# A second scan replaced by a reciprocal, constants and f moved between engines, identity products dropped

**Profile.** One profiled execution on the slowest core, in us unless ns is written; L12 is line 12 of the kernel. 1 busy time (PEld: TensorE's weight loads), 2 busy tenths in 40 slices (PEclk: granted clock), 3 DMA queues, 4 the chain that ended last, 5 costly groups with the idle time before them and its releaser, 6 DMA issues.

```text
span 876.4 us, 15638 instructions
## 1 busy us (share of the span) xinstructions
PE 812.8 (93%) x5704; PEld 786.5 (90%) x5704; DVE 514.0 (59%) x1088; ACT 448.0 (51%) x816; POOL 96.2 (11%) x116
## 2 busy tenths in 40 slices
PE   5999999667669999999999999999999999999995
PEld 4887878556569999999999999999999999999994
DVE  6999999677632662564266256436615633661662
ACT  2454545334452872593286258328626832862542
POOL 1211112000030002011100201100020120001001
PEclk9999999767779999999999999999999999999998
DMA  8986769950056171443417135341713524160000
GB/s 217 258 223 195 216 203 292 198 105 0 1 119 176 49 144 55 145 81 81 141 41 142 54 144 91 80 151 25 138 54 144 100 74 158 21 132 28 1 1 28
DMA packets 27799, 98.65 MB, mean 113 GB/s; under 512 B 4400, under 2 KB 7472, under 8 KB 25840
## 3 DMA queue, kind: packets, MB, share of 16 engines
q0 software_dynamic: 8480, 40.90, 22.2%
q1 hardware_dynamic: 12656, 46.75, 16.7%
q10 hardware_dynamic: 6624, 10.49, 4.4%
HBM read 88.68 MB, written 9.44 MB: 112 GB/s over the span
## 4 chain that ended last, share of the span: by engine, by line
PE 77%; DVE 15%; issue 4%; ACT 1%; POOL 1%; DMA 1%; DVEq 0%; SPq 0%; ACTq 0%; POOLq 0%
PE ps L1371 23%; PE ps L1372 23%; PE ps L1373 23%; DVE after L912 3%; PE ps L1296 2%; DVE kt L927 2%; DVE b L918 1%; DVE at L952 1%; DVE qt L926 1%; PE ps L1245 1%; PE ps L1217 1%; PE ps L1366 1%; PE ps L1211 1%; PE ps L1204 1%; PE ps L1223 1%
## 5 line engine op out<-in xcount | busy, mean ns | idle before, releaser
L1371 PE MATMUL ps<-m_hi,w_hi 128*128 128x384 f32 x384 | 130.8, 341 | 0.2 <-DVE m_lo L1166 0.2
L1373 PE MATMUL ps<-w_hi,h_lo 128*128 128x384 f32 x384 | 129.7, 338 | 0.0
L1372 PE MATMUL ps<-w_lo,h_hi 128*128 128x384 f32 x384 | 129.3, 337 | 0.0
L1372 PE MATMUL ps<-m_lo,w_hi 128*128 128x384 f32 x384 | 129.1, 336 | 0.0
L1373 PE MATMUL ps<-m_hi,w_lo 128*128 128x384 f32 x384 | 129.0, 336 | 0.0
L1371 PE MATMUL ps<-w_hi,h_hi 128*128 128x384 f32 x384 | 128.8, 335 | 0.0
L1153 DVE SCALAR_TENSOR_TENSOR h_lo<-ps,h_hi 128x384 fp32r<-128x384 f32 x64 | 35.7, 558 | 153.6 <-ACT h_hi L771 153.6
L771 ACT ACTIVATE h_hi<-ps 128x384 fp32r<-128x384 f32 x64 | 31.5, 492 | 147.1 <-PE ps L1373 147.1
L1173 DVE TENSOR_TENSOR h_lo<-turn,h_hi 128x384 fp32r<-128x384 f32 x128 | 70.9, 554 | 57.6 <-ACT h_hi L794 57.6
L804 ACT ACTIVATE turn<-ps,quarter 128x384 f32<-128x384 f32 x128 | 73.8, 577 | 46.2 <-PE ps L1373 46.2
L798 ACT ACTIVATE turn<-turn 128x384 f32<-128x384 f32 x128 | 67.5, 527 | 42.5 <-DVE turn L1183 42.5
(11 more groups left out here) (238 smaller groups left out, 1552.2 us busy)
## 6 DMA issues: line engine op xcount, KB each, us to landing
w_lo<-in_w_dram POOLq DMA_DIRECT2D x16, 1536.0 KB, 11.1
w_raw<-in_w_dram SPq DMA_DIRECT2D x14, 1536.0 KB, 7.0
zqk<-in_zqk_dram SPq DMA_DIRECT2D x42, 192.0 KB, 3.5
w_raw<-in_wfirst_dram SPq DMA_DIRECT2D x24, 256.0 KB, 4.0
w_lo<-in_wfirst_dram POOLq DMA_DIRECT2D x2, 3072.0 KB, 18.5
vin<-in_vpad_dram ACTq DMA_DIRECT2D x22, 256.0 KB, 4.1
x_rows<-y ACTq DMA_DIRECT2D x24, 192.0 KB, 3.4
zqk<-in_zqk_dram SPq DMA_DIRECT2D x42, 96.0 KB, 3.4
```

The source lines that it names most:

```text
L1371: nc.tensor.matmul(out, w[0], x[0], start=first, stop=False)
L1372: nc.tensor.matmul(out, w[0], x[1], start=False, stop=False)
L1373: return nc.tensor.matmul(out, w[1], x[0], start=False, stop=last)
```

**Old kernel.**

- Median of 3 runs: 877.53 us (877.0 to 877.65)
- The profiled execution's own time: 878.09 us
- Its span: 876.4 us
- Busy, whole span: PE, DVE, ACT, POOL: 812.8, 514.0, 448.0, 96.2 us

**Computes.**

```python
f = 1.0 / (1.0 + np.exp(-f_logit))
for t in range(S):
    state = f[:, :, t, :, None] * state + np.einsum('bhd,bhe->bhde', k[:, :, t], v[:, :, t])
    y[:, :, t] = np.einsum('bhd,bhde->bhe', q[:, :, t], state)
x = y of all heads, as rows of tokens
# each expert takes the N // E tokens with the largest logits x @ w_gate, in order of the logit
out[mask] = np.maximum(x[mask] @ w1[e], 0.0) @ w2[e]      # for every expert e
h = out @ w_in
return (h * np.cos(h)) @ w_out
```

**Modification.** f is made by ScalarE, right behind the tanh, in place of GpSimd. The scan backwards has max with 1e-20 in place of adding zero, and b is its reciprocal, 128x512; the second scan, the total's clamp and its reciprocal are gone, and GpSimd copies the total. Both sets of routing constants are made by GpSimd during chunks 3 to 9. There are no identity products in the chunks any more, and more of them ahead of the experts. The rows of the tokens' places are taken apart with rounding, the one-hot comparison has bf16 inputs, and the last two slots of the last expert are interleaved. The loads of the first two gate logits change order.

```diff
-    FILL = 4
+    FILL = 0
...
-    WARM = 10
+    WARM = 16
+    WARM_TOKENS = 4
...
-            f_tokens = f[:, 1:1 + NP * (C + 1)].rearrange("p (j t) -> p j t", t=C + 1)[:, :, 0:C]
-            pool.wait_ge(scans_ready, 1)
...
+            made_steps = [0]
+
+            def made(ins):
+                made_steps[0] += 1
+                ins.then_inc(levels_made, 1)
+                pool.wait_ge(levels_made, made_steps[0])
+
+            def next_constants():
+                made(nc.gpsimd.tensor_scalar(power_i[:], levf[:], float(127 - 2 - 16), float(1 << 23), ALU.add, ALU.mult))
...
+            def levels():
+                pool.wait_ge(ready, 1)
+                made(nc.gpsimd.tensor_copy(partf[:], part[:]))
+                made(nc.gpsimd.tensor_scalar(grpf[:], partf[:], 1.0 / LEVELS, (LEVELS - 1) / (2.0 * LEVELS), ALU.mult, ALU.subtract))
...
             for n in range(NT):
-                pool.wait_ge(tanh_done, n + 1)
-                if n >= 1:
-                    pool.wait_ge(b_done, n)
-                nc.gpsimd.tensor_scalar(f_tokens, zqk[:, n % SLOTS, 0], 0.5, 0.5, ALU.mult, ALU.add).then_inc(f_done, 1)
-                if n == SLOTS:
+                pool.wait_ge(after_done, n + 1)
+                if n % NC == 0 and n > 0:
+                    pool.wait_ge(lowest_done, n // NC + 1)
+                nc.gpsimd.tensor_copy(total[:, n % NC], after[:, :, 0]).then_inc(total_kept, 1)
+                if n == 3:
                     route_constants()
+                if n == 5:
+                    levels()
+                if n == 7:
+                    coarse_constants()
+                if n == 9:
+                    next_constants()
...
                 nc.scalar.activation(z, z, ACT.Tanh, scale=0.5).then_inc(tanh_done, 1)
+                n = bi * NC + c
+                if isinstance(n, int) and n == 0:
+                    act.wait_ge(scans_ready, 1)
+                else:
+                    act.wait_ge(after_done, n)
+                act.wait_ge(tanh_done, n + 1)
+                nc.scalar.activation(f_tokens, z, ACT.Copy, bias=0.5, scale=0.5).then_inc(f_done, 1)
...
-            nc.vector.memset(seed[:, :, 0:C], 0.0)
+            nc.vector.memset(seed[:, :, 0:C], LEAST)
             nc.vector.memset(seed[:, :, C:C + 1], 1.0).then_inc(scans_ready, 1)
-            nc.vector.memset(over[:], 0.0).then_inc(scans_ready, 1)
...
                 dve.wait_ge(f_done, n + 1)
                 if not start:
                     dve.wait_ge(kt_done, n)
-                nc.vector.tensor_tensor_scan(flat(after)[:, ::-1], f[:, 1:][:, ::-1], seeds[:, ::-1], 0.0, ALU.mult, ALU.add).then_inc(after_done, 1)
+                    dve.wait_ge(total_kept, n)
+                nc.vector.tensor_tensor_scan(flat(after)[:, ::-1], f[:, 1:][:, ::-1], seeds[:, ::-1], 0.0, ALU.mult, ALU.max).then_inc(after_done, 1)
                 dve.wait_ge(after_done, n + 1)
-                nc.vector.tensor_scalar(total[:, c], after[:, :, 0], LEAST, None, ALU.max).then_inc(over_done, 1)
-                dve.wait_ge(over_done, 2 * n + 1)
-                nc.vector.reciprocal(over[:, :, 0], total[:, c]).then_inc(over_done, 1)
-                dve.wait_ge(over_done, 2 * n + 2)
-                nc.vector.tensor_tensor_scan(flat(b), f[:, 0:NP * (C + 1)], flat(over), 0.0, ALU.mult, ALU.add).then_inc(b_done, 1)
+                nc.vector.reciprocal(b[:], after[:, :, 1:C + 1]).then_inc(b_done, 1)
 
             def scaled(bi, c):
 
                 dve.wait_ge(qk_loaded[c % SLOTS], bi * (32 * NC // SLOTS) + 32 * (c // SLOTS + 1))
                 dve.wait_ge(b_done, n + 1)
 
-                nc.vector.tensor_tensor(qt[:, c % 2, :, :], zqk[:, c % SLOTS, 1], b[:, :, 1:C + 1], ALU.mult).then_inc(qt_done, 1)
+                nc.vector.tensor_tensor(qt[:, c % 2, :, :], zqk[:, c % SLOTS, 1], b[:], ALU.mult).then_inc(qt_done, 1)
...
-                        route_constants()
...
-            next_constants()
...
-            then(nc.vector.tensor_copy(pos_i[:], pos[:]))
-            nc.vector.tensor_single_scalar(hl_i[:, 0, :], pos_i[:], 7, ALU.logical_shift_right)
-            then(nc.vector.tensor_single_scalar(hl_i[:, 1, :], pos_i[:], P - 1, ALU.bitwise_and))
-            nc.vector.tensor_copy(hl[:], hl_i[:]).then_inc(hl_set, 1)
-            dve.wait_ge(hl_set, 1)
-
-            nc.vector.tensor_tensor(ohh1[:], tile_no[:, None, :].to_broadcast([P, NT, NT]), hl[:, 0, :, None].to_broadcast([P, NT, NT]), ALU.is_equal).then_inc(ohh1_set, 1)
+            then(nc.vector.tensor_scalar(first_row[:], pos[:], (P - 1) / 2.0, P * ROUND, ALU.subtract, ALU.add))
+            nc.vector.scalar_tensor_tensor(lane[:], first_row[:], P * ROUND, pos[:], ALU.subtract, ALU.subtract).then_inc(lane_set, 1)
+            dve.wait_ge(lane_set, 1)
+            nc.vector.tensor_scalar(first_row[:], first_row[:], P * ROUND, None, ALU.subtract).then_inc(first_row_set, 1)
+            dve.wait_ge(first_row_set, 1)
+
+            nc.vector.tensor_tensor(ohh1[:], tile_row[:, None, :].to_broadcast([P, NT, NT]), first_row[:, :, None].to_broadcast([P, NT, NT]), ALU.is_equal).then_inc(ohh1_set, 1)
             dve.wait_ge(ohh1_set, 1)
-            nc.vector.tensor_tensor(ohh[:, :, 0, :], ohh1[:], tile_no[:, :, None].to_broadcast([P, NT, NT]), ALU.mult).then_inc(ohh_tile_set, 1)
+            nc.vector.tensor_tensor(ohh[:, :, 0, :], ohh1[:], tile_row[:, :, None].to_broadcast([P, NT, NT]), ALU.mult).then_inc(ohh_tile_set, 1)
             for part_no in range(OH_PARTS):
                 tiles = slice(part_no * NT // OH_PARTS, (part_no + 1) * NT // OH_PARTS)
                 shape = [P, NT // OH_PARTS, P]
-                nc.vector.tensor_tensor(ohl[:, tiles, :], irow[:, None, :].to_broadcast(shape), hl[:, 1, tiles, None].to_broadcast(shape), ALU.is_equal).then_inc(ohl_set, 1)
+                nc.vector.tensor_tensor(ohl[:, tiles, :], lanes[:, None, :].to_broadcast(shape), lane[:, tiles, None].to_broadcast(shape), ALU.is_equal).then_inc(ohl_set, 1)
             dve.wait_ge(idx_sum, 1)
-            then(nc.vector.tensor_copy(idxf[:], idx_ps[:, NT:2 * NT]))
-            then(nc.vector.scalar_tensor_tensor(idxf[:], idx_ps[:, 0:NT], float(P), idxf[:], ALU.mult, ALU.add))
-            nc.vector.tensor_copy(idx[:], idxf[:]).then_inc(idx_set, 1)
+            with nc.allow_low_precision("sums of a tile's first row and a lane are whole numbers under N"):
+                nc.vector.tensor_reduce(idx[:], idx_ps.rearrange("p (a i) -> p i a", a=2), AX.X, ALU.add).then_inc(idx_set, 1)
...
-            def outputs(n, c, keep_busy):
-
-                if keep_busy:
-                    for i in range(FILL):
-                        nc.tensor.matmul(pt[:, 0:P], ident[:], ident[:], start=True, stop=True)
+            def inside(n, c):
+
                 pe.wait_ge(at_done, 2 * n + 2)
                 if not isinstance(n, int) or n >= 1:
                     pe.wait_ge(yT_copied, n)
                     for a in range(2):
                         i = nc.tensor.matmul(py[DP * a:DP * (a + 1), j * C:(j + 1) * C], vin[:, c % SLOTS, 2 * j + a, :], at[:, a, j, :],
                                              start=(j == 0), stop=(c == 0), skip_group_check=True)
+                return i
+
+            def earlier(n, c, i):
...
-                        outputs(n - 1, (c - 1) % NC, True)
+                        i = inside(n - 1, (c - 1) % NC)
+                        if not (last and c == NC - 1):
+                            earlier(n - 1, (c - 1) % NC, i)
...
+                    if last and c == NC - 1:
+                        earlier(n - 1, c - 1, None)
...
+                    if older:
+                        for i in range(FILL):
+                            nc.tensor.matmul(pt[:, 0:P], ident[:], ident[:], start=True, stop=True)
...
+                if t > 0:
+                    for i in range(WARM_TOKENS):
+                        nc.tensor.matmul(acc[0][:, 0:P], ident[:], ident[:], start=True, stop=True)
                 for d in range(KD):
                     m = nc.tensor.transpose(xt_first[d][:, t * P:(t + 1) * P], xg[:, t, d * P:(d + 1) * P], ident[:])
                     if t == TT - 1:
                         m.then_inc(xt_turned, 1)
+
+            for i in range(WARM_TOKENS):
+                nc.tensor.matmul(acc[0][:, 0:P], ident[:], ident[:], start=True, stop=True)
...
+                    if last and j >= M2 - 2:
+                        if j == M2 - 1:
+                            slot(M1 + j - 1)
+                            tokens_out(j - 1, 0)
+                            tokens_out(j - 1, 1)
+                            slot(M1 + j)
+                            tokens_out(j, 0)
+                            tokens_out(j - 1, 2)
+                            tokens_out(j, 1)
+                            tokens_out(j, 2).then_inc(consumed, 2)
```

(123 more changed lines are left out.)

**Outcome.** The changed kernel takes 912.75 us (907.71 to 916.67, 4 runs, two near 908 and two near 916) against 877.36 us before (877.0 to 877.65, 4 runs): a ratio of 1.04, 95% interval 1.0334 to 1.0467, slower. The profiled execution took 909.02 us, its span is 907.3 us.

The account below looks back on a forecast made before the run. The prediction took the attention's chain of waits through VectorE, at first TensorE, as the bound: about 21 us over 23 steps, 4.0 from search constants, about 3 from the first set, another 3 elsewhere; about 31 us, giving 847 us (836 to 859).

Parts of the forecast that it names:

- The size of the reciprocal: VectorE, each attention chunk: the gained 128x512 reciprocal was taken to cost 0.6 to 0.7 us.
- this case: VectorE's divider holds each element for eight passes: reciprocal about 3.7 us, kernel about 920 us; chance 3%.
- The mechanism: Attention chunks: VectorE and TensorE each fall to about 5.2 us, step from mean 6.37 to 5.4 to 5.5 us.
- The part behind the attention: Routing: search constants 4.0 us, first set about 3; fewer steps behind the search, narrower one-hot comparison and start another 3.
- the first set of constants: Routing constants at the last chunk's end: the set takes 5.2 us, of which about 3 us count as gain.
- The constants inside the search: Routing search: they take 4.0 us of the path and go, almost whole.
- The one-hot comparison: Routing: narrower; with fewer steps behind the search and the start, it gives another 3 us together.
- The dropped identity products: TensorE in the attention chunks: loses 1.09 us a chunk and is left with about 5.2 us.
- denser transfers: Attention stage: transfers, busy for 0.74 to 0.90 of the time, get denser, so the gain may be smaller.

**Why the prediction was wrong.**

The main cause: one reciprocal of 128x512 float32 takes 3.353 us on VectorE, each of 24 times, and VectorE sets the step of the attention. It stands in for about 1.6 us of work (a scan of 1.23 us and two small operations of 0.18 us). In the kernel before, this exchange alone (the clamp of the total stays) costs 39.5 us (916.08 against 876.62 us); in the changed kernel, undoing it alone gives 41.7 us back (871.01 against 912.75 us). Every other part of the change together is a gain of 5.6 us (871.01 against 876.62 us), and by the profiles it lies behind the attention: with the scan put back the last outputs of the attention were copied at 166.97 us, in the kernel before at 164.02.

- **The size of the reciprocal was the step that failed.** The prediction took 0.6 to 0.7 us for it, because a reciprocal of four elements takes 180 ns where a clamp of four takes 175. That compares two operations at one size, and tells how their fixed parts differ as much as what an element costs. The 175 was a mean, too, raised by slow instances of up to 257 ns; by medians it is 180 against 170. One operation at two sizes tells it, and the kernel before has both: besides the reciprocal of four, it has one of a single element, once. The answer for that line of the kernel before (duration in ns, least, median and greatest, then the first and last start in us) is:

```profile
L995 DVE RECIPROCAL scale<-scale x1: 164/164/164, 170.6 to 170.6; 128x1 f32<-128x1 f32 x1
```

  Three more elements take 16 ns more, 5.3 ns each; 512 elements at that rate are an estimated 2.9 us. Measured from 4 to 512 elements it is (3353 - 180) / 508 = 6.2 ns each. The prediction named this case, with 3.7 us and about 920 us, but gave it 3%, by the comparison that misleads. The Trainium skill (VectorE: DVE Perf Modes, "First, the fixed hardware budget") says that the divide is iterative, with a repeat count of 8; the trace agrees that it passes slowly, with 3353 ns against 698 ns for a product of the same size in the same place, but no run here shows the passes.

- **The mechanism was right.** The prediction said that with a cheap operation there the step would fall from a mean of 6.37 to 5.4 or 5.5 us, VectorE and TensorE being nearly even. (The mean before was 6.29 us, from the first scan to the last.) With a product of 0.70 us in the reciprocal's place (the division left out) it was 5.41 us. The last outputs of the attention were then copied at 145.35 us: 18.7 us earlier than in the kernel before, where about 21 were forecast, and 58.7 us earlier than in the changed kernel (204.03). 909.02 - 58.7 gives an estimated 850 us, near the forecast of 847. That run's own total, 1007.83 us, doesn't show it, since its logits made the search longer.

- **The part behind the attention came out at 9.1 us, against about 10 forecast**, but not by the terms given. Moving the first set of constants to GpSimd gave about 3 us, as said: VectorE took up the last chunk's logits 3.0 us after the copy of the outputs ended before, and at once after. Of these 3.0 us the constants themselves ran for 1.2; in the other 1.8 VectorE stood idle behind them, and the trace names no wait. The constants inside the search gave 2.5 us, not 4.0: VectorE then waited 1.59 us for TensorE's transposes, which the constants had hidden. The one-hot comparison gave nothing: with bf16 in place of float32 inputs it takes 1216 ns, before 1217. The remaining 3.6 us weren't taken apart, so the sum fits in part by luck.

- **The dropped identity products aren't the cause.** TensorE's granted clock fell from 1.00 in the chunks before to 0.76 (46 to 88 us) and 0.81 (88 to 150 us), shares of full speed that mix the two levels, 2.4 and 1.2 GHz. The main reason is that TensorE had to wait for VectorE: without identity products and with a product for the reciprocal the clock stood at 1.00 and 0.96 in the same stretches, and with the identity products and the reciprocal in the kernel before at 0.92 and 0.91. The identity products do hold the clock up in part. Putting them back into the changed kernel, in another place of TensorE's order, raised it to 0.92 and 0.83 and took about 9 us off (903.76 against 912.75 us, medians measured beside other runs of the kernel before; 5 us by the fastest runs), of a loss of 35.

- **The transfers weren't the limit of the changed kernel.** The prediction feared denser transfers; at a step of 7.85 us they are thinner, busy for 0.56 to 0.58 of the time. At 5.41 us they were busy for 0.89 to 0.94, and two of the last three copies of outputs waited 2.37 and 2.92 us for an earlier store. So the fear was not idle for the step that was forecast.

**What to carry to other kernels.**

Before an operation takes a wide tile, price it by its time per element, read from the same operation at two sizes in a trace; one tiny instance beside another operation shows mostly fixed cost. On an engine that sets the step, fewer instructions can be more work: one reciprocal here costs more than two scans. A lower granted clock beside a slower kernel may be the effect of the new wait, and is checked by removing the wait.

**What the runs showed of the hardware.**

- The reciprocal of 128x512 float32 on VectorE takes 3352 to 3353 ns in all 24 instances of the changed kernel, 6.2 ns for each further element of a partition; a scan of 128x516 takes 1229 ns.
- The same comparison of 128x1024 with broadcast inputs takes 1217 ns with float32 and 1216 with bf16 inputs, the output bf16 in both.
- With the product in the reciprocal's place (step 5.41 us, transfers busy for 0.94 of the time from 88 to 150 us) ScalarE's last copy of outputs waited 2.92 us for an earlier store; at a step of 7.85 us it waited 1.23 us, for TensorE. Whether the denser transfers slowed that store was not shown.
